# Splitting the first MLP of a fused attention-and-two-MLPs kernel into four plain tiles and two seven-product turns

**Profile.** The page is one execution under the profiler, slowest core; times in us unless marked ns, Lnnn a source line. Parts: engine busy times, 40 slices in busy tenths (PEclk is TensorE's granted clock), DMA queues, the critical chain, the costliest instruction groups (busy, mean ns, idle before and its releaser), DMA issues.

```text
span 864.8 us, 15369 instructions
## 1 busy us (share of the span) xinstructions
PE 851.4 (98%) x5961; PEld 792.3 (92%) x5961; DVE 500.5 (58%) x822; ACT 405.7 (47%) x981; POOL 190.0 (22%) x231
## 2 busy tenths in 40 slices
PE   8999999999999999999999999999999999999998
PEld 6899999999989999999999889988989889898986
DVE  6754555545544542343336676678675778676663
ACT  6653454344433532232224565466564565555552
POOL 6789233443324426441000000000000000000000
PEclk9999999999999999999999999999999999999999
DMA  9972269536953544651267594434564434544301
GB/s 313 354 190 89 80 212 230 139 98 219 221 159 99 166 122 152 213 189 61 86 240 259 149 321 127 122 111 121 159 222 119 120 114 121 161 145 122 110 1 73
DMA packets 85304, 136.37 MB, mean 158 GB/s; under 512 B 6000, under 2 KB 38896, under 8 KB 85232
## 3 DMA queue, kind: packets, MB, share of 16 engines
q1 hardware_dynamic: 82496, 126.21, 45.8%
q0 software_dynamic: 2736, 9.18, 5.7%
HBM read 102.86 MB, written 32.51 MB: 157 GB/s over the span
## 4 chain that ended last, share of the span: by engine, by line
PE 91%; DMA 3%; DVE 2%; ACT 2%; POOL 1%; issue 1%; SPq 0%; DVEq 0%; ACTq 0%; POOLq 0%
PE ps L822 22%; PE ps L726 21%; PE ps L755 21%; PE ps L794 20%; DMA vd<-v_in 2%; PE ps L677 1%; PE ps L658 1%; PE ps L635 1%; PE ps L607 1%; ACT ps L904 1%; PE ps L650 1%; PE ps L662 1%; DMA vb<-vx_in 1%; DMA qkd<-qkf_in 0%; PE ps L629 0%
## 5 line engine op out<-in xcount | busy, mean ns | idle before, releaser
L794 PE MATMUL ps<-x7h,wr 128*128 128x384 f32 x672 | 145.5, 338 | 3.4 <-DVE hid L1263 1.6
L794 PEld LDWEIGHTS ps<-x7h,wr 128*128 128x128 f32 x672 | 121.0, 188 | 19.7 <-DVE hid L1263 2.7
L726 PE MATMUL ps<-xh,wi_hi 128*128 128x384 f32 x384 | 131.3, 342 | 0.6 <-issue 0.2
L755 PE MATMUL ps<-gh,wo_hi 128*128 128x384 f32 x384 | 130.6, 340 | 0.0
L755 PE MATMUL ps<-gl,wo_hi 128*128 128x384 f32 x384 | 128.6, 335 | 0.0
L726 PE MATMUL ps<-xh,wi_lo 128*128 128x384 f32 x384 | 128.5, 335 | 0.0
L726 PE MATMUL ps<-xl,wi_hi 128*128 128x384 f32 x384 | 128.5, 335 | 0.0
L755 PE MATMUL ps<-gh,wo_lo 128*128 128x384 f32 x384 | 128.4, 334 | 0.0
L1248 DVE TENSOR_TENSOR ps<-ps,fn 128x384 f32<-128x384 f32 x96 | 54.2, 565 | 126.5 <-ACT fn L937 126.3
L822 PE MATMUL ps<-w_hi,g2l 128*128 128x512 f32 x288 | 114.1, 396 | 0.0
L822 PE MATMUL ps<-w_lo,g2h 128*128 128x512 f32 x288 | 113.7, 395 | 0.0
(11 more groups left out here) (139 smaller groups left out, 1367.0 us busy)
## 6 DMA issues: line engine op xcount, KB each, us to landing
wr<-w_seven SPq DMA_DIRECT2D x168, 256.0 KB, 2.7
w_seven<-prep SPq DMA_DIRECT2D x32, 448.0 KB, 4.2
qk<-qkx_in SPq DMA_DIRECT2D x20, 512.0 KB, 5.5
w_split<-prep_out SPq DMA_DIRECT2D x16, 512.0 KB, 3.9
qkd<-qkf_in POOLq DMA_DIRECT2D x9, 640.0 KB, 8.0
vb<-vx_in SPq DMA_DIRECT2D x20, 256.0 KB, 4.7
y_between<-stage SPq DMA_DIRECT2D x6, 768.0 KB, 4.7
xr<-y_between SPq DMA_DIRECT2D x6, 768.0 KB, 6.2
```

Source lines behind the costliest of these rows:

```text
L726: mm = MM(ps[:, h_bank(s), 0:NT], w, xx[:, kc, :], start=(n == 0), stop=(n == last))
L755: mm = MM(ps[:, j, 0:NT], w[:, c % 4, cols], gg[:, :], start=(first and n == 0), stop=(last and n == 2))
L794: mm = MM(ps[:, bank, 0:NT], weights[:, hl, kc, :].bitcast(F32R), xx[:, kc, :], start=(i in (0, 1, 3) and n == 0), stop=(n == 3 * HALF - 1 ...
```

**Old kernel.**

| What | Value |
|---|---|
| Median of the timed runs | 868.37 us |
| Profiled execution, own time / span | 866.56 us / 864.8 us |
| Granted TensorE clock, whole span | 1.0 of full |
| TensorE matmul busy | 851.4 us, 98% |
| TensorE weight load busy | 792.3 us, 92% |
| VectorE / ScalarE / GpSimd busy | 500.5 / 405.7 / 190.0 us |
| Chain that ended last, share of TensorE | 91% |

**Reference program.**

```python
x = attn_out.transpose(0, 2, 1, 3).reshape(2304, 512)   # attn = local part + pooled part
h = x @ w_in;   x = (h - np.tanh(h)) @ w_out            # first MLP
h = x @ w2_in;  out = (h * np.cos(h)) @ w2_out          # second MLP
```

**Change tried.**

- The first MLP's first 1280 tokens go through the old scheme in four tiles of 384, 256, 384 and 256 tokens, 64 steps in place of 96. The attention's starts are set anew (`start_of`): the last unit starts at half step 110, where it was 108.
- The last 1024 tokens go through seven products, in two turns of 512 tokens (blocks of 2 x 128 features by 256 tokens), 8 windows each. A window has 42 matmuls of 256 columns and, for two blocks of hidden features, 24 matmuls of 512 columns in `contract1`.
- The sums of the first MLP's weights are not prepared in DRAM. GpSimd makes four sums of 256 x 256 blocks and splits them, for each pair of hidden blocks and again in the second turn, two windows ahead, over the parts of `wi_hi` and `wi_lo` that are free by then. In the first eight windows it also does two `split_out`, now with two buffers in place of four.
- The ring `x` holds 1024 tokens; the result between the MLPs is stored in one layout over all tokens. Sums of blocks are made in place; copies and sums of a pair land directly in `hid`. Of the second MLP only places and waits change.

```diff
-NT = 384
-TILES = T // NT
+TILE_ENDS = (384, 640, 1024, 1280)
+TILES = len(TILE_ENDS)
 STEPS = TILES * FC
+HN = 256
+TURNS1 = (T - TILE_ENDS[-1]) // (2 * HN)
+WINDOWS1 = TURNS1 * NP
...
 def side_upto(k):
     w, i = k // GROUPS7, k % GROUPS7
+    if w == 0:
+        return (2, 4, 6, 8, 10, 11, 12)[i]
+    if w == 1:
+        return SIDE_FIRST + (0, 0, 0, 1, 2, 3, 4)[i]
+    if w < WINDOWS1:
+        return SIDE_FIRST + KC * (2 * w - 3) + (1, 2, 3, 4, 5, 6, 8)[i]
...
         def start_of(u):
-            return 5 * (u - FIRST) - 2 + (u - FIRST >= 13) + 2 * (u - FIRST >= 19)
+            n = u - FIRST
+            return 5 * n - 2 + max(0, min(n - 7, 5)) + (n >= 20) + (n >= 21)
...
+            def contract1(e, j):
+                c, turn_ = e % (2 * NP) + (1 if e % 2 == 0 else -1), e // (2 * NP)
...
+                hi, lo = wo_hi[c // 4], wo_lo[c // 4]
+                for n, (w, gg) in enumerate(((hi, g1h[e % 3]), (lo, g1h[e % 3]), (hi, g1l[e % 3]))):
...
+                    mm = MM(ps[:, j, :], w[:, c % 4, cols], gg[:, :], start=(first and n == 0), stop=(last and n == 2))
...
             def product(k):
...
+                if w < WINDOWS1:
+                    blocks, ready_h, ready_l, n_of = (x1h[i], x1l[i]), x1h_done, x1l_done, w // NP
+                    weights_of = lambda hl, kc: weights1(w, i, hl, kc)
+                    if i in (2, 3, 4, 5):
+                        pe.wait_ge(s_split, after(w + 1))
...
-                for hl, xx in ((0, x7h[i]), (1, x7h[i]), (0, x7l[i])):
+                for hl, xx in ((0, blocks[0]), (1, blocks[0]), (0, blocks[1])):
...
-                        mm = MM(ps[:, bank, 0:NT], weights[:, hl, kc, :].bitcast(F32R), xx[:, kc, :],
+                        mm = MM(ps[:, bank, 0:HN if w < WINDOWS1 else N2], weights_of(hl, kc), xx[:, kc, :],
...
+            def sums_of_weights(v):
+                gp.wait_ge(raw_ld[v % 2], 16 * (v // 2 + 1))
+                r = raw[v % 2]
+                a21, a11, a22, a12 = (r[:, HALF * half:HALF * (half + 1), f * P:(f + 1) * P] for half in range(2) for f in range(2))
+                for n, (dst, a, c, op) in enumerate(((a22, a21, a22, ALU.add), (a21, a11, a21, ALU.subtract),
+                                                     (a11, a22, a11, ALU.subtract), (a12, a12, a11, ALU.subtract))):
+                    if n > 0:
+                        gp.wait_ge(s_sum, after(5 * v + n))
+                    TT(dst, a, c, op).then_inc(s_sum, 1)
+
+            def split_sums(v):
+                if v < 2:
+                    gp.wait_ge(h_done, after(STEPS - FC + 8 * v + 7))
+                else:
+                    gp.wait_ge(c_done, after(GROUPS7 * (v - 2) + 6))
+                hi, lo = sums_at(v)
+                sums = raw[v % 2][:, :, :].rearrange("p (n c) (f x) -> p n (c f) x", n=2, f=2)
+                gp.wait_ge(s_sum, after(5 * v + 4))
+                nc.gpsimd.tensor_scalar(hi, sums, 1.0, 1.0, ALU.mult, ALU.mult).then_inc(s_sum, 1)
+                gp.wait_ge(s_sum, after(5 * v + 5))
+                TT(lo, sums, hi.bitcast(F32), ALU.subtract).then_inc(s_split, 1)
...
-            for c in range(FC):
-                split_out(c)
+            for v in range(2):
+                sums_of_weights(v)
+                split_sums(v)
+            for w in range(WINDOWS1 - 2):
+                if w < NP:
+                    split_out(2 * w)
+                    split_out(2 * w + 1)
+                sums_of_weights(w + 2)
+                split_sums(w + 2)
```

More of the change, by code:

```diff
@@ L22 @@
 KC = DM // P
-NT = 384
-TILES = T // NT
 FC = FF // P
+TILE_ENDS = (384, 640, 1024, 1280)
+TILES = len(TILE_ENDS)
+WIDTHS = tuple(e - a for a, e in zip((0,) + TILE_ENDS, TILE_ENDS))
+NT = max(WIDTHS)
 STEPS = TILES * FC
+HN = 256
+TURNS1 = (T - TILE_ENDS[-1]) // (2 * HN)
+ITEMS = TILES + TURNS1
+ITEM_ENDS = TILE_ENDS + tuple(TILE_ENDS[-1] + 2 * HN * (i + 1) for i in range(TURNS1))
+N2 = 384
 WG = 4
@@ L99, in token_pieces @@
             assert (filled[p0:p1, a:e] == state).all()
-            cuts = [a] + [t for t in range(a + 1, e) if t % RING == 0 or (t == NT and u == FIRST - 2 and part == "main")
+            cuts = [a] + [t for t in range(a + 1, e) if t % RING == 0 or (t == TILE_ENDS[0] and u == FIRST - 2 and part == "main")
                                  or state[t - a] != state[t - a - 1]] + [e]
@@ L108, with tile_start @@
 PIECES = token_pieces()
+def tile_start(t):
+    return TILE_ENDS[t] - WIDTHS[t]
 def units_for(tile, kc):
-    return 1 + max(u for u in range(NU) if any(p0 <= kc < p1 and c < (tile + 1) * NT and d > tile * NT
+    return 1 + max(u for u in range(NU) if any(p0 <= kc < p1 and c < TILE_ENDS[tile] and d > tile_start(tile)
                                                for _, p0, p1, c, d, _ in PIECES[u]))
@@ L191, in build @@
         x = at("x", 128, [P, KC, RING], F32)
-        xh = [at(f"xh{i}", 140 + 12 * i, [P, KC, NT], F32R) for i in range(2)]
-        xl = [at(f"xl{i}", 146 + 12 * i, [P, KC, NT], F32R) for i in range(2)]
-        stage = at("stage", 164, [P, KC, NT], F32)
+        xh = [at(f"xh{i}", (144, 156)[i], [P, KC, WIDTHS[i]], F32R) for i in range(2)]
+        xl = [at(f"xl{i}", (150, 160)[i], [P, KC, WIDTHS[i]], F32R) for i in range(2)]
+        stage = at("stage", 164, [P, KC * NT], F32)
         gh = [at(f"gh{i}", 170 + 1.5 * i, [P, NT], F32R) for i in range(3)]
@@ L205, in build @@
[L205 to L211, removed]
@@ L212, in build @@
-        stage2 = at("stage2", 0, [P, UNITS2, DM], F32)
-        prep_out = [at(f"prep_out{i}", 182 + 4 * i, [P, 2, DM], F32) for i in range(4)]
+        x1h, x1l = ([at(f"{name}{i}", o, [P, HALF, HN], F32R) for i, o in enumerate(places)]
+                    for name, places in (("x1h", (144, 148, 152, 182, 186, 190, 194)), ("x1l", (146, 150, 154, 184, 188, 192, 162))))
+        t3_first = at("t3_first", 196, [P, HALF, HN], F32)
+        raw = [at(f"raw{i}", 198 + 4 * i, [P, KC, 2 * P], F32) for i in range(2)]
@@ new lines, in build @@
+        hid1 = [at(f"hid1_{i}", 156 + 2 * i, [P, 2 * HN], F32) for i in range(3)]
+        g1l, g1h = ([at(f"{name}{i}", o + 4 * i, [P, 2 * HN], F32R) for i in range(3)] for name, o in (("g1l", 170), ("g1h", 172)))
+        fn1 = [at(f"fn1_{i}", 164 + 2 * i, [P, 2 * HN], F32) for i in range(2)]
+        last_tile = at("last_tile", 178, [P, KC * HN], F32)
+        y_rows = [at(f"y_rows{i}", o, [P, 2 * HN], F32) for i, o in enumerate((140, 194, 160, 162))]
+        xr = at("xr", 128, [P, 2, KC, N2], F32)
@@ L253, in build @@
         w2o_ld = [sem(f"w2o_ld{n}") for n in range(WG)]
-        out_ld = [sem(f"out_ld{i}") for i in range(4)]
-        out_split, out_stored = sem("out_split"), [sem(f"out_stored{i}") for i in range(4)]
+        out_ld = [sem(f"out_ld{i}") for i in range(2)]
+        out_split, out_stored = sem("out_split"), [sem(f"out_stored{i}") for i in range(2)]
         y_stored, stored = sem("y_stored"), sem("stored")
@@ L274, in build @@
         c_done, copied, added = sem("c_done"), sem("copied"), sem("added")
+        raw_ld, s_sum, s_split = [sem(f"raw_ld{i}") for i in range(2)], sem("s_sum"), sem("s_split")
+        t1_summed, x1h_done, x1l_done = sem("t1_summed"), sem("x1h_done"), sem("x1l_done")
+        f1_done, g1_done, g1h_done, g1l_done = sem("f1_done"), sem("g1_done"), sem("g1h_done"), sem("g1l_done")
         f2_done, g2_done, g2h_done, g2l_done = sem("f2_done"), sem("g2_done"), sem("g2h_done"), sem("g2l_done")
@@ L377, in last_of, with row_count, rows_at, stored_upto @@
             return 2 * NP * t + 2 * NP - 1
+        def row_count(t, j):
+            return o_count(FC * t + FC - 1, j) if t < TILES else o1_count(2 * NP * (t - TILES + 1) - 1, j)
+        def rows_at(t, j):
+            if t < TILES - 1:
+                return stage[:, j * WIDTHS[t]:(j + 1) * WIDTHS[t]]
+            if t == TILES - 1:
+                return last_tile[:, j * HN:(j + 1) * HN]
+            return dead_x[:, j, :] if t < ITEMS - 1 else y_rows[j][:, :]
+        def stored_upto(item):
+            return 16 * (item + 1) + (16 * (KC - 1) if item == ITEMS - 1 else 0)
         def wi_hi_of(n, kc):
@@ L464, in store_y @@
                 sp.wait_ge(ev_dve, after(2 * t + 2))
-                sp.dma_start(y[t], stage[:, :, :].rearrange("p a n -> p (a n)")).then_inc(y_stored, 16)
+                tokens = slice(ITEM_ENDS[t - 1] if t else 0, ITEM_ENDS[t])
+                if t < TILES:
+                    rows = stage[:, 0:KC * WIDTHS[t]] if t < TILES - 1 else last_tile[:, :]
+                    sp.dma_start(y[:, :, tokens], rows.rearrange("p (a n) -> p a n", a=KC)).then_inc(y_stored, 16)
+                elif t < ITEMS - 1:
+                    sp.dma_start(y[:, :, tokens], dead_x).then_inc(y_stored, 16)
+                else:
+                    for j in range(KC):
+                        sp.dma_start(y[:, j, tokens], y_rows[j][:, :]).then_inc(y_stored, 16)
             def load_prep(k):
@@ L556, in _ @@
             sp.wait_ge(gathered, after(NU))
```

(210 more changed lines are left out.)

318 lines of the change are left out of this document (222 added, 96 removed).

**Outcome.** Slower: a run takes 6.9% more time than it did.

The changed kernel takes 928.45 us, the median of five runs (926.81 to 930.07), against 868.38 us: a ratio of 1.069, with a 95% interval of 1.0674 to 1.0706. It is slower by 60 us. The profiled execution has a span of 926.6 us, against 864.8 us.

What follows compares the result with a forecast made beforehand. The prediction took TensorE, 98% busy, to bound the kernel. From 868.38 us, 11 us less of first-MLP matmuls and 3.5 us given back to attention, chain and stage change gave 861 us, range 856 to 869.

Steps and rivals of the forecast that it cites:

- It falls behind by half a microsecond to one a window for eight windows, from a lead of over ten: GpSimd in the first eight windows of products: its lead of over ten would absorb falling 0.5 to 1 us behind each.
- The size of a window on GpSimd: GpSimd's four sums, split and two halves of split_out: 10.8 us against TensorE's window of 10.4 us.
- Both are 0.45 ns a column, so a matmul of 256 columns should take 0.115 us.: First MLP's matmuls on TensorE: 256 columns cost 0.115 us, cutting 397 us to 386.3 us, 11 us less.
- I put 3.5 us on that: Attention and the hidden-tanh-contraction chain beside shorter steps, plus one more change of stage: 3.5 us given back.
- The strongest way to the other side: Weights set a floor under short matmuls: at 0.125 us, 1440 narrow ones lose 14 us, kernel 875 us; slower overall 0.12.

**Why the prediction was wrong.**

**The main cause.** The first MLP's weight sums, new work for GpSimd, could start only when the chain of sixteen preparations for the second MLP was through. That chain has one buffer, took 13 to 15 us a link in its last 95 us, and its last store was issued at 331.7 us, where it was 329.3 us before the change. Before, TensorE then still had 145 us of plain matmuls ahead of it. TensorE reached the first product that needs a sum at 327.1 us and stood until 346.9. With the last eight preparations left out the kernel took 900.5 us in place of 928.4; with only the first two windows' sums left out, 913.4 us. Leaving out the same preparations in the kernel before gave 3 us. So this cause accounts for some 25 of the 60 us, and the slow windows of GpSimd (below) for 11; some 20 us are left to waits that the trace names but no run took away.

**"It falls behind by half a microsecond to one a window for eight windows, from a lead of over ten, so it should not stop TensorE, or hardly", said of GpSimd.** This is the step that failed. Its lead was a term put in without a row. The prediction compared GpSimd's work for a window with TensorE's and took a lead for granted. It never asked when GpSimd's first sum can start. The kernel before showed it: its last preparation is stored at 329.3 us, and the changed kernel waits for all sixteen stores before it loads the raw weights. There was no lead but a lag of 20 us.

**The size of a window on GpSimd.** The prediction said 10.8 us of sums and splits against 10.4 us of TensorE's matmuls; it was 12.0 to 12.3 against 10.6. The durations from the kernel before were too short for this stretch, 1.337 and 0.620 us for the halves of a split against 1.386 and 0.905. So GpSimd set the pace in those windows once nothing else held them. With the last eight preparations left out and the fourth tile's store moved forward the kernel took 898.6 us, with 9.0 us of waits for GpSimd's split sums; with GpSimd's splitting of `w2_out` taken out of the windows too, these waits were gone and it took 887.6 us: 11 us less.

**The wait that hid another.** The 11.1 us wait behind the store of the fourth tile's result looked like a cause of its own. With that store alone moved forward the kernel still took 926.8 us, and 8.8 us reappeared as waits for split sums.

**"Both are 0.45 ns a column, so a matmul of 256 columns should take 0.115 us."** It takes 0.12 us at full clock, inside the 0.11 to 0.13 that the rows allowed. Over 1440 matmuls that is 7 us, so the first MLP's matmuls fell by 3.7 us and not 11 us. Even without a single wait the change had less than 4 us to win; but this term alone would not have made the kernel slower.

**"I put 3.5 us on that", on what attention loses beside shorter steps.** Ahead of the first product the loss is 21.2 us. Part of it is the chain again: preparations stand in SyncE's queue between the loads of queries, and TensorE waited 6.1 us for one such load. With the last eight preparations left out, the waits for queries fell from 7.6 to 2.0 us; with the fourth tile's store moved forward as well, the first product starts at 314.6 us in place of 324.1, which leaves about 12 us. The waits there have names: 3.8 us for the low part of the activation, 2.9 us for the softmax rows, 2.4 us for a copy of the result, together 9 us that the kernel before does not have. That the shorter steps cause them was read from the traces and not tried.

**The strongest way to the other side** was named as a floor under short matmuls, 875 us. The floor is small, 0.005 us for a matmul of 256 columns; the slower kernel came from another place.

**The lowered clock.** After the waits of 19.8 and 11.1 us the granted clock is 0.50, the lower of its two levels (1.2 GHz). Matmuls of 256 columns then start 0.21 us apart for the next 4.6 us (346.9 to 351.5). The granted clock is 0.50 again from 380.6 to 385.6 us, and 0.53 from 447.0 to 450.6, behind a wait of 2.4 us. In the stretch of the first MLP's products, TensorE's busy time is 8 us above full pace, most of it in these three stretches: at half pace the first two alone lost 2.3 and 2.5 us. So each long wait cost more than its length. Behind the wait of 6.1 us for queries it was the same (0.54 from 289 to 294 us).

What stays open: with the last eight preparations left out, the fourth tile's store moved forward and GpSimd relieved in the windows, the kernel is still 19 us slower than before. Its trace puts 12.7 us of this ahead of the first product, 11.4 us inside the windows (7.7 us of that in waits for ScalarE and VectorE) and 1.4 us in the second MLP, less 5.8 us of saved matmuls. What part of those is order, and what part VectorE held up by GpSimd, was not separated.

**What to carry to other kernels.**

When a change gives an engine work that the critical path will need, look up in the trace when that engine, its buffer and the queue that feeds it come free, before comparing rates; a chain with one buffer in turn has a time of its own and need not shrink with the work that used to hide it. A saving on the busiest engine pulls every later need forward, so ask for each side chain by how much it could still move. And one wait may hide another: take it away together with its neighbours before counting on its length.

**What the hardware showed that was not expected.**

VectorE and GpSimd hold each other up. In one window of the kernel with the last eight preparations left out and the store moved forward, VectorE's subtraction of 128x512, both inputs in SBUF, starts at 350.91 us and takes 2.88 us; GpSimd's split runs from 350.52 to 353.23 us, and VectorE ends 0.56 us behind it. The sum with one input in PSUM takes 0.41 us there. GpSimd loses too: in the changed kernel its four sums of 128x256 take 3.13 us at 340.03 us, where VectorE does nothing, and 4.59 us at 357.49, beside VectorE's subtractions and splits. Over 400 to 500 us of the changed kernel, with GpSimd busy for about 90% of the time, the groups of VectorE show:

```profile
L1513 DVE TENSOR_TENSOR g1l<-fn,g1h 128x512 fp32r<-128x512 f32 x18 | 24.2, 1343 | 1.4 <-ACT g1h L1134 1.4
L1509 DVE TENSOR_TENSOR fn<-hid,fn 128x512 f32<-128x512 f32 x19 | 19.2, 1010 | 11.6 <-ACT fn L1124 11.5
L1504 DVE TENSOR_TENSOR hid<-ps,hid 128x256 f32<-128x256 f32 x27 | 11.2, 419 | 15.4 <-PE ps L951 15.4
```

From 505 to 530 us, when GpSimd has nearly finished, the same three take 727, 686 and 421 ns. The Trainium skill says in "SBUF — State Buffer", section "Who interferes with whom", that an instruction of VectorE with two SBUF inputs contends with a GpSimd instruction that reads SBUF, that the ports they share are an exclusive lock, and that one with at most one SBUF input does not contend, outside the two-port modes; this case's trace agrees, with the 2.88 us above, and with the unchanged 0.42 us of the sum that reads PSUM.

Matmuls of 256 columns start 0.12 us apart, those of 384 and 512 columns 0.172 and 0.23 us; the last two are in proportion to their columns, the first is 4% above it. The Trainium skill gives in "TensorE: Matmul & The Clock Gate", section "Back-to-back issue gap", columns / 2.4 + 2.5 ns for a single matmul in isolation, from which I estimate 109 ns for 256 columns; here it is 120 ns with a weight load for each, and the measurement decides.
